# Layer 1 of a fused attention and MLP kernel: one tile of 576 tokens a batch going up, 512 of them going down, and the other 64 of every batch in one last tile

### Which function is being tuned?

```python
p_packed = sm_attn(p, k, v)
out = sm_attn(q, p_packed, p_packed)
x = np.ascontiguousarray(attn_out.transpose(0, 2, 1, 3)).reshape(B * S, H * D)

h = x @ w_in            # layer 1
sp = np.where(h > 20.0, h, np.log1p(np.exp(np.minimum(h, 20.0))))
g = h * np.tanh(sp)     # Mish
x = g @ w_out

h = x @ w_in            # layer 2
g = h - np.tanh(h)
return (g @ w_out).astype(np.float32)
```

### Which lines change?

The first batch keeps its two tiles of 288 tokens. Batches 2 to 8 have one tile each (T = 2 to 8), with 16 chunks instead of 32. Up covers all 576 tokens of a chunk in two PSUM banks, 256 and 320 columns wide, both of which must be free before the next chunk goes up. Mish is two instructions: over 512 tokens (256 of each bank), and over the other 64, whose g is stored to memory four chunks at a time. Down is 512 tokens wide. A last tile (T = 9) loads the g of the 7 x 64 = 448 left tokens, rounds it and goes down alone. The work between the chunks is laid out anew over 16 chunks a batch: the two scores_p and their Exps stand at chunks 2 and 3 (before at 3 and 5 of the first tile), packed_rows at 8 (13), scores_q at 9 and 10 (1 and 3 of the second tile), packed_w at 11, 13, 15 and 1 (5, 9, 13 and 1); VectorE's steps move with them. There are 14 weight sums a tile in all of T = 2 to 9. g_hi and g_lo have 3 buffers (4), w_in_raw one (2). The output's tokens come in another order, which the host puts right.

```diff
-    NT1 = 2 * B
+    NU1 = B + 1
+    NT1 = NU1 + 1
     TN = 512
+    UP_N = (256, S - 256)
+    REST = S - TN
+    LN = (B - 1) * REST
...
-    WB = 18
-    EVEN_W = (0, 2, 4, 9, 10, 11, 14, 15)
-    ODD_W = (0, 2, 3, 4, 7, 8, 10, 11, 14, 15)
+    WB = 14
+    W_AT = (0, 0, 4, 7, 7, 8, 8, 9, 11, 12, 12, 14, 14, 15)
...
+    g_left_over = nc.dram_tensor("g_left_over", (P, FC, B - 1, REST), F32).ap()
...
+        def batch_of(T):
+            return max(T - 1, 0)
+        def tokens1(T):
+            return HT if T < 2 else TN if T < NU1 else LN
+        def first1(T):
+            return sum(tokens1(t) for t in range(T))
+        def g_source(n):
+            T, c = n // FC, n % FC
+            return g_left[c // 4][:, c % 4, :] if T == NU1 else g_all1[:, n % 2, 0:tokens1(T)]
+        def w_in_at(m):
+            return w_in_odd if m == 1 or m == 3 else w_in_raw
...
             def load_w_in(b, n):
                 m = b * NF + n
-                if m >= 2:
+                if m > NF:
+                    sp.wait_ge(pw_done, m * NR)
+                elif m >= 2:
                     sp.wait_ge(pw_done, (m - 1) * NR)
-                sp.dma_start(w_in_raw[:, m % 2], w1_in.rearrange("(c p) f -> p c f", p=P)[:, :, n * FW:(n + 1) * FW]
-                             ).then_inc(w_in_in[m % 2], 16)
...
+            def store_rest(T, part):
+                sp.wait_ge(mish_ready, T * FC + 4 * (part + 1))
+                sp.dma_start(g_left_over[:, 4 * part:4 * (part + 1), T - 2, :], g_rest[:, part % 2 * 4:part % 2 * 4 + 4, :]
+                             ).then_inc(rest_stored[part % 2], 16)
+            def load_left(part):
+                sp.wait_ge(h_done, (NU1 - 1) * FC + (FC // 2 if part < 2 else FC))
+                sp.wait_ge(rest_stored[part % 2], 16 * ((B - 2) * 2 + part // 2 + 1))
+                sp.dma_start(g_left[part][:, :, :], g_left_over[:, 4 * part:4 * (part + 1)].rearrange("p c t n -> p c (t n)")
+                             ).then_inc(left_in[part], 16)
 
...
+            def attention(b, c):
                 if c == 1:
                     packed_w(b, NF - 1)
-                elif b + 1 < B and (c == 3 or c == 5):
-                    scores_p(NR * (b + 1) + (c - 3) // 2)
-                elif b + 1 < B and c == 13:
+                elif b + 1 == B:
+                    return
+                elif c == 2 or c == 3:
+                    scores_p(NR * (b + 1) + c - 2)
+                elif c == 8:
                     packed_rows(NR * (b + 1))
                     packed_rows(NR * (b + 1) + 1)
-            def attention_even_late(b, c):
-                if b + 1 < B and c == 13:
+                elif c == 9 or c == 10:
+                    scores_q(NR * (b + 1) + c - 9)
+                elif c == 11 or c == 13 or c == 15:
+                    packed_w(b + 1, (c - 11) // 2)
+            def attention_late(b, c):
+                if b + 1 < B and c == 8:
                     tr_packed(NR * (b + 1))
                     tr_packed(NR * (b + 1) + 1)
 
-            def attention_odd(b, c):
-                if b + 1 == B:
-                    return
-                if b == 0 and c == 0:
-                    packed_rows(NR + 1)
-                elif c == 1 or c == 3:
-                    scores_q(NR * (b + 1) + c // 2)
-                elif c == 5 or c == 9 or c == 13:
-                    packed_w(b + 1, c // 4 - 1)
             def up1(T, c):
-                n, b = T * FC + c, T // 2
+                n, b = T * FC + c, batch_of(T)
                 if n == 0:
                     pe.wait_ge(pw_lo_first, NR)
                 elif n == 1:
                     pe.wait_ge(pw_lo_ready, NR)
-                elif T % 2 == 0 and c % NF == 0:
+                elif T != 1 and c % NF == 0:
                     pe.wait_ge(pw_lo_ready, NR * (b * NF + c // NF + 1))
                 if T < 2 and c == 0:
                     pe.wait_ge(a2_lo_ready, NR * (T + 1))
-                elif T % 2 == 0 and c == 0:
+                elif c == 0:
                     pe.wait_ge(a2_lo_ready, NR * (b + 2))
-                if n >= 2:
+                if T >= 2:
+                    pe.wait_ge(mish_ready, n)
+                elif n >= 2:
                     pe.wait_ge(mish_ready, n - 1)
                 f = c // NF
                 cols = slice(c % NF * P, (c % NF + 1) * P)
-                tokens = slice(T % 2 * HT, (T % 2 + 1) * HT)
-                for r in range(NR):
-                    w_hi, w_lo = (w[f // 2][:, f % 2 * NR + r, cols] for w in (up_hi, up_lo))
-                    x_hi, x_lo = (x[b % 2][:, r, tokens] for x in (a2_hi, a2_lo))
-                    nc.tensor.matmul(h1_ps[c % 2][:, 0:HT], w_hi, x_hi, start=r == 0, stop=False)
-                    nc.tensor.matmul(h1_ps[c % 2][:, 0:HT], w_hi, x_lo, start=False, stop=False)
-                    last = nc.tensor.matmul(h1_ps[c % 2][:, 0:HT], w_lo, x_hi, start=False, stop=r == NR - 1)
+                halves_of = [(c % 2, T * HT, HT)] if T < 2 else [(0, 0, UP_N[0]), (1, UP_N[0], UP_N[1])]
+                for bank, first, width1 in halves_of:
+                    for r in range(NR):
+                        w_hi, w_lo = (w[f // 2][:, f % 2 * NR + r, cols] for w in (up_hi, up_lo))
+                        x_hi, x_lo = (x[b % 2][:, r, first:first + width1] for x in (a2_hi, a2_lo))
...
-                    gh, gl = g_hi1[:, n % 4, :], g_lo1[:, n % 4, :]
-                    nc.tensor.matmul(y_ps[j][:, 0:HT], w_out_hi[:, c, js], gh, start=c == 0, stop=False)
-                    nc.tensor.matmul(y_ps[j][:, 0:HT], w_out_hi[:, c, js], gl, start=False, stop=False)
-                    last = nc.tensor.matmul(y_ps[j][:, 0:HT], w_out_lo[:, c, js], gh, start=False, stop=c == FC - 1)
+                    gh, gl = g_hi1[:, n % 3, 0:width1], g_lo1[:, n % 3, 0:width1]
+                    nc.tensor.matmul(y_ps[j][:, 0:width1], w_out_hi[:, c, js], gh, start=c == 0, stop=False)
+                    nc.tensor.matmul(y_ps[j][:, 0:width1], w_out_hi[:, c, js], gl, start=False, stop=False)
+                    last = nc.tensor.matmul(y_ps[j][:, 0:width1], w_out_lo[:, c, js], gh, start=False, stop=c == FC - 1)
...
+                    elif T == 1:
+                        attention_tile1(c)
+                        up1(T, c)
+                        if c == 0:
+                            tr_packed(NR + 1)
+                    elif T < NU1:
+                        attention(batch_of(T), c)
+                        up1(T, c)
...
             def mish(n):
+                T, c = n // FC, n % FC
                 act.wait_ge(h_done, n + 1)
                 if n >= 2:
                     act.wait_ge(g_lo_ready, n - 1)
-                nc.scalar.activation(g_all1[:, n % 2, :], h1_ps[n % 2][:, 0:HT], ACT.Mish).then_inc(mish_ready, 1)
+                if T < 2:
+                    nc.scalar.activation(g_all1[:, n % 2, 0:HT], h1_ps[n % 2][:, 0:HT], ACT.Mish).then_inc(mish_ready, 1)
+                    return
+                nc.scalar.activation(halves(g_all1[:, n % 2, :]), halves(h1_both)[:, :, 0:UP_N[0]], ACT.Mish)
+                part = (T - 2) * 4 + c // 4
+                if part >= 2:
+                    act.wait_ge(rest_stored[part % 2], 16 * (part // 2))
+                nc.scalar.activation(g_rest[:, c % 8, :], h1_ps[1][:, UP_N[0]:UP_N[1]], ACT.Mish).then_inc(mish_ready, 1)
 
             def round_g1(n):
-                act.wait_ge(mish_ready, n + 1)
-                if n >= 4:
-                    wait_down(act, n - 4)
-                nc.scalar.copy(g_hi1[:, n % 4, :], g_all1[:, n % 2, :]).then_inc(g_hi_ready, 1)
+                T, c = n // FC, n % FC
+                if T < NU1:
+                    act.wait_ge(mish_ready, n + 1)
+                else:
+                    act.wait_ge(left_in[c // 4], 16)
+                if n >= 3:
...
+                elif T < NU1:
+                    if b + 1 < B:
+                        if c == 2 or c == 3:
+                            exp1(NR * (b + 1) + c - 2)
+                        elif c == 10:
+                            exp2(NR * (b + 2))
+                            exp2(NR * (b + 2) + 1)
+                        elif c == 13:
+                            round_a2(NR * (b + 2))
+                            round_a2(NR * (b + 2) + 1)
+                    elif c >= 12:
                         round_x(0, c - 12)
-                    elif 2 <= c < 2 + NWQ - w_first(B - 1):
-                        round_w(w_first(B - 1) + c - 2)
-                elif T == NT1 - 1:
-                    if c in (0, 2, 3):
-                        round_x(0, 4 + (c + 1) // 2)
-                elif T % 2 == 0:
...
             def lo_g1(n):
                 dve.wait_ge(g_hi_ready, n + 1)
-                nc.vector.tensor_tensor(g_lo1[:, n % 4, :], g_all1[:, n % 2, :], g_hi1[:, n % 4, :].bitcast(F32),
+                width1 = tokens1(n // FC)
+                nc.vector.tensor_tensor(g_lo1[:, n % 3, 0:width1], g_source(n), g_hi1[:, n % 3, 0:width1].bitcast(F32),
```

(214 more changed lines are left out.)

58 lines of the change are left out of this document (33 added, 25 removed).

### What does the profiler show before the change?

The page is one execution under the profiler, slowest core; times in us unless marked ns, Lnnn a source line. Parts: engine busy times, 40 slices in busy tenths (PEclk is TensorE's granted clock), DMA queues, the critical chain, the costliest instruction groups (busy, mean ns, idle before and its releaser), DMA issues.

```text
span 1408.6 us, 25549 instructions
## 1 busy us (share of the span) xinstructions
PE 1390.1 (99%) x9668; PEld 1226.1 (87%) x9668; DVE 783.4 (56%) x1189; ACT 732.0 (52%) x1372; POOL 132.9 (9%) x182
## 2 busy tenths in 40 slices
PE   5999999999999999999999999999999999999999
PEld 3899989899898998999988888888888888888899
DVE  5643352543525335363436596668855795668566
ACT  4656465664656656564544445444545454444453
POOL 0001321212222222222000000000000000000000
PEclk9999999999999999999999999999999999999999
DMA  7844654666546565333156777767776877677899
GB/s 268 293 155 154 195 195 136 222 190 214 197 142 236 155 219 182 119 135 122 48 176 194 253 209 235 198 206 255 219 212 193 264 212 225 194 223 208 273 376 326
DMA packets 194233, 289.79 MB, mean 206 GB/s; under 512 B 43840, under 2 KB 71232, under 8 KB 194112
## 3 DMA queue, kind: packets, MB, share of 16 engines
q1 hardware_dynamic: 194112, 288.16, 64.5%
HBM read 236.32 MB, written 51.77 MB: 205 GB/s over the span
## 4 chain that ended last, share of the span: by engine, by line
PE 97%; DMA 1%; DVE 1%; ACT 1%; issue 0%; SPq 0%; ACTq 0%; DVEq 0%
PE y_ps L760 9%; PE y_ps L758 9%; PE y_ps L759 9%; PE y_ps L809 9%; PE y_ps L810 9%; PE y_ps L808 9%; PE h_ps L808 7%; PE h_ps L810 7%; PE h_ps L809 7%; PE h_ps L741 6%; PE h_ps L743 5%; PE h_ps L742 5%; PE at_ps L664 2%; PE at_ps L622 1%; PE at_ps L600 1%; PE at_ps L644 1%
## 5 line engine op out<-in xcount | busy, mean ns | idle before, releaser
L1211 DVE TENSOR_TENSOR g_lo<-g_all,g_hi 128x288 fp32r<-128x288 f32 x256 | 122.2, 477 | 342.5 <-ACT g_hi L924 341.2
L758 PE MATMUL y_ps<-g_hi,w_out_hi 128*128 128x288 f32 x1024 | 302.0, 295 | 0.0
L760 PE MATMUL y_ps<-g_hi,w_out_lo 128*128 128x288 f32 x1024 | 301.6, 294 | 0.0
L759 PE MATMUL y_ps<-g_lo,w_out_hi 128*128 128x288 f32 x1024 | 301.4, 294 | 0.0
L918 ACT ACTIVATE g_all<-h_ps 128x288 f32<-128x288 f32 x256 | 105.9, 414 | 242.5 <-PE h_ps L743 241.7
L759 PEld LDWEIGHTS y_ps<-g_lo,w_out_hi 128*128 128x128 f32 x1024 | 192.1, 188 | 0.0
L758 PEld LDWEIGHTS y_ps<-g_hi,w_out_hi 128*128 128x128 f32 x1024 | 192.1, 188 | 0.0
L760 PEld LDWEIGHTS y_ps<-g_hi,w_out_lo 128*128 128x128 f32 x1024 | 192.1, 188 | 0.0
L741 PE MATMUL h_ps<-a_hi,up_hi 128*128 128x288 f32 x512 | 158.5, 310 | 5.2 <-DVE a_lo L1173 5.2
L743 PE MATMUL h_ps<-a_hi,up_lo 128*128 128x288 f32 x512 | 151.4, 296 | 0.0
L742 PE MATMUL h_ps<-a_lo,up_hi 128*128 128x288 f32 x512 | 151.2, 295 | 0.0
(11 more groups left out here) (132 smaller groups left out, 2635.4 us busy)
## 6 DMA issues: line engine op xcount, KB each, us to landing
w_ring<-w_products SPq DMA_DIRECT2D x560, 256.0 KB, 3.0
w_in_raw<-in_moe_w_in SPq DMA_DIRECT2D x32, 1024.0 KB, 5.3
w_products<-w_new SPq DMA_DIRECT2D x112, 256.0 KB, 2.2
v_nat<-in_v SPq DMA_DIRECT2D x16, 640.0 KB, 5.7
kT<-in_k SPq DMA_DIRECT2D x16, 576.0 KB, 4.9
qT<-in_q SPq DMA_DIRECT2D x16, 576.0 KB, 5.7
x_layer<-y_sb SPq DMA_DIRECT2D x64, 144.0 KB, 3.4
w_raw<-in_moe_w_out SPq DMA_DIRECT2D x16, 512.0 KB, 4.1
```

Source lines behind the costliest of these rows:

```text
L758: nc.tensor.matmul(y_ps[j][:, 0:HT], w_out_hi[:, c, js], gh, start=c == 0, stop=False)
L759: nc.tensor.matmul(y_ps[j][:, 0:HT], w_out_hi[:, c, js], gl, start=False, stop=False)
L760: last = nc.tensor.matmul(y_ps[j][:, 0:HT], w_out_lo[:, c, js], gh, start=False, stop=c == FC - 1)
L1211: nc.vector.tensor_tensor(g_lo1[:, n % 4, :], g_all1[:, n % 2, :], g_hi1[:, n % 4, :].bitcast(F32), ALU.subtract).then_inc(g_lo_ready, 1)
```

### How long did it take before?

| | before |
|---|---|
| median of 3 runs | 1413.24 us (1411.36 to 1413.53) |
| profiled execution | 1410.57 us, its span 1408.6 us |
| granted TensorE clock, mean | 0.998 of full speed |
| TensorE busy | 1390.1 us (99%), 9668 matmuls |
| VectorE, ScalarE, GpSimd busy | 783.4, 732.0, 132.9 us (56%, 52%, 9%) |

### What was expected?

The prediction took TensorE's queue to bound layer 1. From 1413.2 us it took 13.9 us of down matmuls, added 6 us of waits for Exp and 1 us for thin ScalarE slack: 1406.3 us, range 1400 to 1414.

### What happened to the run time?

Run time stayed within half a per cent, up by 0.33%.

| | before | after |
|---|---|---|
| median | 1413.41 us (1411.20 to 1413.77, 10 runs) | 1417.39 us (1415.28 to 1420.72, 10 runs) |
| profiled execution | 1410.57 us, span 1408.6 us | 1419.41 us, span 1417.6 us |
| matmuls | 9668 | 8516 |
| TensorE busy | 1390.1 us | 1386.8 us |

The ratio is 1.0033 (95% interval 1.0023 to 1.0043): slower by 0.33%, where 0.5% faster was forecast. The two profiled executions are further apart than the medians: that of after lies 2.0 us above its median, that of before 2.8 us under its own.

What follows compares the result with a forecast made beforehand.

Steps and rivals of the forecast that it cites:

- What bounds the stage: TensorE's own queue: Layer 1: TensorE busy 99% of the span, so the change is worth its effect on that queue, plus new waits.
- Down matmuls: 13.9 us less: Down product, batches 2 to 8: 2688 matmuls of 288 (357.0 us) become 1344 of 512 and 192 of 448.
- A wait of 1 us for Exp in each of six batches, 6 us: Second scores_p needs the first's Exp, 3.6 us after up; TensorE has only 2.72 us of down matmuls between.
- ScalarE, VectorE and GpSimd have room: Layer 1: these engines have room on average, ScalarE being busy half of the span.
- g's way through memory has whole chunks of slack: The round trip of g through memory has whole chunks of slack; no time was added for it.
- 1 us more for thin slack: ScalarE at chunks 10 and 11: Exp, then rounding and a table load, while one Mish frees both banks; 1 us added.
- the way to the other side, 1420 us: Mish late in three or four chunks of each batch, 2 to 3 us a batch more, about 1420 us; slower 0.10.

### Why was the prediction wrong?

The prediction was 1406.3 us (1400 to 1414), faster; measured were 1417.4 us against 1413.4 us, slower by 0.33%. **The main cause of the outcome: the wider tiles did save TensorE 9.6 us of work in layer 1, and more than that came back as waits, above all because ScalarE works in order and things that wait stood ahead of what TensorE needs.** Six waits of TensorE for the Exp of a batch's first scores_p cost 6.2 us. Two stops of ScalarE, at the rounding of a weight sum for layer 2 that waited for memory, cost TensorE 4.2 us. One wait for w_in cost 1.7 us. That is 12.1 us of waits against 9.6 us saved. In the profiled execution two stretches at half clock behind the stops cost 3.4 us more; only three of ten executions have a mean clock as low as this profile's (0.995), so the median does not rest on them. With the second scores_p and its Exp one chunk later and a few transfers in another order, and the same matmuls, the kernel took 1404.9 us, 0.6% less than the kernel before.

- *What bounds the stage: TensorE's own queue.* Right. Splitting each 512-wide down matmul into two of 256 columns cost 11.5 us, though no other engine got more to do.
- *Down matmuls: 13.9 us less.* The mechanism was right, the size too large. It was the count of matmuls of each width times the steady distance from one to the next, 226.7 ns at 512 columns. Behind the narrow up matmuls the first five wide ones take 25 ns a chunk more, 2.8 us in all. Also a pair of up matmuls of 256 and 320 columns takes 267 ns, where two of 288 took 265.6 ns (1.0 us), and 448 columns 203 ns and not 200 ns (0.5 us). 9.6 us remain. That fewer and wider matmuls pay comes from a part that does not depend on the width: 226.7 ns at 512 and 120.0 ns at 256 columns give 0.417 ns a column, one column a cycle of 2.4 GHz, and 13.3 ns besides. With each 512-wide down matmul split into two of 256, a batch took 82.78 us in place of 80.75 us. The Trainium skill, *TensorE: Matmul & The Clock Gate*, section "Wait — 56ns, not 53.3ns?", has the same form for a warm array, columns by 2.4 GHz and about 2.5 ns a matmul. The slope agrees with this trace; the fixed part is five times as long in this kernel, and the measurement decides. Why it is longer here is not shown. By the page's 2.5 ns the change would have saved only 1152 x 2.5 ns = 2.9 us, an estimate.
- *A wait of 1 us for Exp in each of six batches, 6 us.* Right: 1.03 us each, 6.2 us. Exp stands behind Mish, the rounding and a table load of 1.28 us, while TensorE had 2.7 us of down matmuls. With the second scores_p and its Exp a chunk later the kernel took 1410.6 us, 6.8 us less than the changed kernel, and a batch took 79.73 us in place of 80.76 us. The Trainium skill, *ScalarE: Activation LUTs*, section "What ACT_TABLE_LOAD costs", has 1283 ns for the load and about 1380 ns of drain with it. The load agrees as printed (1.28 us). A drain is not seen here: the load starts 0.02 us after the end of the rounding ahead of it, and Exp starts 0.01 us after the load's end.
- *ScalarE, VectorE and GpSimd have room, and g's way through memory has whole chunks of slack; 1 us more for thin slack.* **This is the step that failed.** The prediction put 1 us in the sum for this, and that at another Exp. ScalarE is busy for half of the span, and it did have room. But its order holds, between two Mishes, roundings of weight sums that wait for memory. Left g itself came in time. It was the transfers issued ahead of others that did harm: two loads of left g ahead of the rows of w_out in the last batch's tile (T = 8), and nine loads of 256 KB ahead of weight stores in the last tile (T = 9). ScalarE stood 6.5 and 6.6 us, and TensorE lost 2.1 us each time. The prediction asked whether the bytes of g arrive, not what they push back. With only the order of these transfers changed, both gaps and both slow stretches were gone (TensorE busy 80.00 us of a window of 80 us that holds both places) and the kernel took 1413.8 us, 3.6 us less than the changed one.
- *The clock.* It was not in the sum at all. Before, it was at 2.4 GHz throughout these batches. In the profile after, each idle time of some 2 us at a ScalarE stop was followed by a stretch with a granted clock of 0.57 over 4 us, 1.7 us lost, so each of these two waits cost nearly twice its length. It goes with the spread of the times: the changed kernel ran from 1415.3 to 1420.7 us, and its three longest executions are the three with the lowest mean clock (0.995); the kernel before ran from 1411.2 to 1413.8 us. But one execution with a mean clock of 1.000 took 1417.5 us, so the loss against before does not need the slow stretches.
- *One Mish frees both banks, so Mish may come late in three or four chunks of each batch (the way to the other side, 1420 us).* The side was right and the reason was not. In batches 2 to 8 TensorE waited for Mish once, and that was at the stop of ScalarE. The wait for Exp did not move to the next up when it was taken out.
- *One buffer for w_in.* Not priced. In the changed kernel TensorE waited for it once, in the fifth batch (T = 5), and lost 1.7 us: the load landed 8.2 us after its issue, where the median of these loads is 5.4 us. With the Exp one chunk later and the transfers reordered, the same wait was there again (1.87 us idle). The loads ahead of it are the same in every batch; why this one is so slow is open. A second buffer was not tried.

Open as well: batch 2 starts 1.9 us later than in the profile before, and 0.4 to 1.9 us later in the profiles of the four other kernels, though the first batch's work is the same. The shift is there at the first up matmul of all already (23.56 us before, 25.52 us after). And the part after layer 1 is 0.9 us longer. With one profile each it can't be told what of that is the change. Of the 4.0 us between the medians, the waits less the saved work give 12.1 - 9.6 = 2.5 us; the other 1.5 us are not placed.

### What carries over to other kernels?

A wider tile is worth the fixed part of the matmuls that it saves; take that from start-to-start spacings, with matmuls of the very neighbours they will have. Then go through each engine's order at the new pace and ask of every instruction ahead of the one that TensorE needs what *it* waits for, transfers above all: an engine that is half idle can still stop for 6 us. When transfers are added, look at which ones are issued behind them on the same engine.

### What did the runs show of the hardware?

- Wide matmuls (512 columns) behind narrow ones (256, 320) are not at once at their steady spacing: 231, 236, 228, 233 and 231 ns for the first five, then 227 ns, as means over the chunks. When the down matmuls of these batches had 256 columns this was gone: they were 120 ns apart from the second on. The reason is not settled.
- TensorE's clock fell to 1.2 GHz after idle times of 1.93 and 1.95 us in the midst of dense matmuls, after one of 1.76 us in the kernel with the transfers in another order, after those of 1.82, 1.88 and 2.53 us in the kernel with the Exp one chunk later, and after one of 1.97 us in the kernel with the split matmuls. It did not fall after one of 1.87 us in the kernel with both of these changes, nor after one of 1.61 us and the six of 0.94 us in the changed kernel. So the same wait may cost 2 us or nearly 4 us.
